# Attention, a routed expert layer and a gated layer on one core: slot numbers by a rounded quotient, more filler on TensorE in the router, the last two steps by rows, the last wait on SyncE

### What does this kernel compute?

```python
def _moe_ref(x, w_gate, w1, w2):              # x 1536 x 512, 8 experts, inner size 1024
    logits = x @ w_gate
    expert_idx = np.argmax(logits, axis=1)
    probs = softmax(logits)                   # shortened
    gate_w = probs[np.arange(N), expert_idx]
    for e in range(E):
        mask = expert_idx == e
        xe = x[mask]
        h = np.maximum(xe @ w1[e], 0.0)
        out[mask] = gate_w[mask, None] * (h @ w2[e])

def _moe2_ref(x, w_in, w_out):                # 512 -> 2048 -> 512
    h = x @ w_in
    sp = np.where(h > 20.0, h, np.log1p(np.exp(np.minimum(h, 20.0))))
    return (h * np.tanh(sp)) @ w_out
```

### Which lines change?

On VectorE the number of a token's block is now `place / 128` rounded to a whole number (by adding and subtracting 1.5 * 2^23), in place of comparisons with all the edges and a sum over them; the one-hot `in_slot` is a comparison with that number. The loop over the blocks of expert 0 on VectorE stands by itself and its bound is loaded ahead of the first split. TensorE gets other counts of filler transposes in the router. In the gated layer ScalarE's table load stands one chunk later and the chunks of `w_out` come one step earlier on ScalarE; GpSimd takes their low parts at steps 0, 0 and 3 in place of 1, 3 and 5. The products of the last two steps are ordered by output bank. SyncE, not GpSimd, waits for the output stores.

```diff
@@ -13,6 +13,7 @@
 
 P = 128
 BIG = 2.0 ** 100
+WHOLE = 1.5 * 2.0 ** 23
 
 
 class Head:
@@ -202,9 +203,8 @@
         first_pos = rb("first_pos", [P, E])
         pos = rb("pos", [P, E, NTT])
         place = rb("place", [P, NTT])
-        reach = rb("reach", [P, NTT, COLS + 1])
         in_slot = rb("in_slot", [P, NTT, COLS])
-        slots_in = rb("slots_in", [P, NTT])
+        block_of = rb("block_of", [P, NTT])
         lane = rb("lane", [P, NTT])
         at_lane = rb("at_lane", [P, NTT, P], F32R)
         tok_in = rb("tok_in", [P, NTT, COLS], F32R)
@@ -513,6 +513,7 @@
 
             for row in range(TT, NTT):
                 sp.dma_start(x[:, row, 0:DM + 1], y_rows[row * P:(row + 1) * P, 0:DM + 1]).then_inc(gathered[row], 16)
+            sp.wait_ge(stored, 16 * NTT)
 
         @block.gpsimd
         def _(pool):
@@ -678,8 +679,11 @@
             for c in range(KC + 1):
                 low_chunk(E + 1, 1, c)
             for s in range(STEPS):
-                if s in (1, 3, 5):
-                    low_chunk(E + 1, 1, KC + 1 + s // 2)
+                if s == 0:
+                    low_chunk(E + 1, 1, KC + 1)
+                    low_chunk(E + 1, 1, KC + 2)
+                if s == 3:
+                    low_chunk(E + 1, 1, KC + 3)
                 if s == GATES - 1:
                     pool.wait_ge(gathered[TT], 16)
                 if s >= FC2 and LAG + 1 <= s % FC2 < LAG + 1 + TT:
@@ -692,7 +696,6 @@
             scatter(row, acc_saved, row + 1)
             scatter(row + 1, acc_saved_act, 1)
             scatter(row + 2, acc_saved, row + 2)
-            pool.wait_ge(stored, 16 * NTT)
 
         @block.scalar
         def _(act):
@@ -866,8 +869,9 @@
             for a in (0, 2):
                 x2_high(0, a)
 
+            high(E + 1, 1, w_out, None, (EARLY,))
             nc.scalar.preload_act_table_set("natural_log_exp_and_others")
-            high(E + 1, 1, w_out, None, (EARLY,))
+            high(E + 1, 1, w_out, None, (KC,))
 
             for s in range(STEPS):
                 n, f = s // FC2, s % FC2
@@ -875,8 +879,8 @@
                 nc.scalar.activation(t_u[:], t_u[:], ACT.Exp).then_inc(u_exp, 1)
                 if turned_at(n, f) is not None:
                     x2_high(n + 1, turned_at(n, f))
-                if s + KC < CHUNKS:
-                    high(E + 1, 1, w_out, None, (s + KC,))
+                if s + KC + 1 < CHUNKS:
+                    high(E + 1, 1, w_out, None, (s + KC + 1,))
 
                 act.wait_ge(w_made, s + 1)
                 nc.scalar.activation(t_seed[s % 2][:], t_w[s % 2][:], ACT.Ln, bias=two[:]).then_inc(ln_made, 1)
@@ -1180,10 +1184,11 @@
             step(nc.vector.tensor_tensor(pos[:], seen[:], last(first_pos[:], NTT), ALU.add))
             step(nc.vector.tensor_tensor(pos[:], pos[:], hot[:], ALU.mult))
             step(nc.vector.reduce_sum(place[:], pos[:].rearrange("p e t -> p t e"), AX.X))
-            step(nc.vector.tensor_tensor(reach[:], last(place[:], COLS + 1), mid(edges[:], NTT), ALU.is_ge))
-            nc.vector.tensor_tensor(in_slot[:], reach[:, :, 0:COLS], reach[:, :, 1:], ALU.subtract)
-            step(nc.vector.reduce_sum(slots_in[:], reach[:, :, 1:], AX.X))
-            step(nc.vector.scalar_tensor_tensor(lane[:], slots_in[:], -float(P), place[:], ALU.mult, ALU.add))
+            step(nc.vector.tensor_scalar(block_of[:], place[:], 1.0 / P, -(P - 1) / (2.0 * P), ALU.mult, ALU.add))
+            step(nc.vector.tensor_scalar(block_of[:], block_of[:], WHOLE, WHOLE, ALU.add, ALU.subtract))
+            nc.vector.scalar_tensor_tensor(lane[:], block_of[:], -float(P), place[:], ALU.mult, ALU.add)
+            step(nc.vector.tensor_tensor(in_slot[:], mid(col_no[:, 0:COLS], NTT), last(block_of[:], COLS),
+                                         ALU.is_equal))
             dve.wait_ge(x_ready, NH)
             nc.vector.tensor_tensor(tok_in[:], in_slot[:], last(tok_no[:], COLS), ALU.mult).then_inc(lane_done, 1)
             for tt in range(0, NTT, 4):
@@ -1254,11 +1259,17 @@
                 dve.wait_ge(y_done, g + 1)
                 nc.vector.tensor_scalar(y_sb[:, 0:DM], ps_y[:], gate_now[:], None, ALU.mult).then_inc(y_saved, 1)
 
+            first_end = dve.value_load(table[0:1, 1:2], min_val=1, max_val=BLOCKS - 2)
             split_x(1, 1)
             dve.wait_ge(gate_full, 1)
             step(nc.vector.tensor_copy(slot_gate[:], ps_w[1][:, 1, 0:COLS]))
             step(nc.vector.tensor_tensor(slot_gate[:], ps_w[1][:, 1, COLS:2 * COLS], slot_gate[:], ALU.add))
-            over_blocks(dve, block_dve)
+            with dve.Fori(0, first_end) as g:
+                block_dve(g, 0, 0)
+            expert_blocks(dve, block_dve, 1, 1, 0)
+            with dve.Fori(1, E // 2) as ep:
+                for par in range(2):
+                    expert_blocks(dve, block_dve, ep * 2 + par, par, ep)
             total = dve.value_load(table[0:1, E:E + 1], min_val=1, max_val=BLOCKS - 2)
             dve.wait_ge(x_loaded, total * 16 + 16)
 
@@ -1615,16 +1626,19 @@
             for i in range(-2, NH + 1):
                 iteration(i)
 
-            keep_busy(17, ps_s[:, 1, :])
+            keep_busy(22, ps_s[:, 1, :])
             pe.wait_ge(hot_done, 1)
             nc.tensor.matmul(ps_o[:, 0, 0:E], below[:], hot_sum[:], start=True, stop=True)
             nc.tensor.matmul(ps_o[:, 0, E:2 * E], ones[:], hot_sum[:], start=True, stop=True).then_inc(rank_done, 1)
-            keep_busy(40, ps_s[:, 1, :])
+            keep_busy(36, ps_s[:, 1, :])
             for tt in range(NTT):
+                if tt in (4, 8):
+                    keep_busy(1, ps_s[:, 1, :])
                 pe.wait_ge(lane_done, tt // 4 + 2)
                 ins = nc.tensor.matmul(ps_s[:, 0, 0:COLS], at_lane[:, tt, :], tok_in[:, tt, :],
                                        start=(tt == 0), stop=(tt == NTT - 1))
             ins.then_inc(tok_full, 1)
+            keep_busy(6, ps_s[:, 1, :])
             pe.wait_ge(table_ready, 1)
             first_end = pe.value_load(table[0:1, 1:2], min_val=1, max_val=BLOCKS - 2)
             keep_busy(9, ps_s[:, 1, :])
@@ -1779,8 +1793,27 @@
                     turn_tile(n + 1, turned_at(n, f))
                 if s >= LAG:
                     down2(s - LAG)
-            for s in range(STEPS - LAG, STEPS):
+            for s in range(STEPS - LAG, STEPS - 2):
                 down2(s)
+
+            def down_rows(s, a):
+                f = s % FC2
+                cols, rows = slice((f % 2) * DM, (f % 2 + 1) * DM), slice(a * P, (a + 1) * P)
+                pe.wait_ge(gh_made, s + 1)
+                nc.tensor.matmul(ps_acc[a][:], g_hi[s % GATES][:, rows], w_hi[1][:, f // 2, cols],
+                                 start=False, stop=False)
+                nc.tensor.matmul(ps_acc[a][:], g_hi[s % GATES][:, rows], w_lo[1][:, f // 2, cols],
+                                 start=False, stop=False)
+                pe.wait_ge(g_ready, s + 1)
+                return nc.tensor.matmul(ps_acc[a][:], g_lo[s % GATES][:, rows], w_hi[1][:, f // 2, cols],
+                                        start=False, stop=(f == FC2 - 1))
+
+            down_rows(STEPS - 2, 0)
+            down_rows(STEPS - 2, 1)
+            down_rows(STEPS - 1, 0).then_inc(acc_full, 1)
+            down_rows(STEPS - 2, 2)
+            down_rows(STEPS - 1, 1).then_inc(acc_full, 1)
+            down_rows(STEPS - 1, 2).then_inc(acc_full, 1)
 
 
 _INS = ["v", "centroids", "moe_w_gate", "moe_w1", "moe_w2", "moe2_w_in", "moe2_w_out"]
```

### What did one profiled run look like?

One profiled execution on the slowest core, in us unless ns is written; L12 is line 12 of the kernel. 1 busy time (PEld: TensorE's weight loads), 2 busy tenths in 40 slices (PEclk: granted clock), 3 DMA queues, 4 the chain that ended last, 5 costly groups with the idle time before them and its releaser, 6 DMA issues. The chain is left out here.

```text
span 808.4 us, 12014 instructions
## 1 busy us (share of the span) xinstructions
PE 790.1 (98%) x4071; PEld 643.3 (80%) x4072; DVE 569.9 (70%) x1058; ACT 340.2 (42%) x510; POOL 403.2 (50%) x299
## 2 busy tenths in 40 slices
PE   8999999999999999999999999999999999999996
PEld 7677777777777668888888888788988998998994
DVE  6676767667676677445445454589998898988884
ACT  4343344344433442134444332364654554554452
POOL 4563456566650014889999776355223223322422
PEclk9999999999999997999999999999999999999999
DMA  6443433334420024878887667350000000000101
GB/s 170 115 100 106 122 86 105 85 105 108 121 57 13 20 105 109 268 240 262 272 261 251 215 208 235 126 174 1 0 1 33 8 1 6 34 1 1 40 0 40
DMA packets 51568, 84.94 MB, mean 105 GB/s; under 512 B 17088, under 2 KB 23232, under 8 KB 51520
## 3 DMA queue, kind: packets, MB, share of 16 engines
q1 hardware_dynamic: 33184, 37.20, 16.0%
q10 hardware_dynamic: 15856, 39.00, 15.2%
q0 software_dynamic: 2480, 8.13, 3.0%
HBM read 60.51 MB, written 10.49 MB: 88 GB/s over the span
## 5 line engine op out<-in xcount | busy, mean ns | idle before, releaser
L630 POOL TENSOR_TENSOR w_lo<-stage,w_hi 128x1024 fp32r<-128x1024 f32 x71 | 169.5, 2417 | 62.3 <-ACT w_hi L825 31.6
L689 POOL TENSOR_TENSOR g_lo<-t_g,g_hi 128x384 fp32r<-128x384 f32 x64 | 69.1, 1080 | 178.0 <-ACT g_hi L864 178.0
L1378 PE MATMUL ps_o<-probs,v 128*65 128x384 f32 x384 | 139.9, 486 | 0.0
L825 ACT CAST w_hi<-stage 128x1024 fp32r<-128x1024 f32 x70 | 73.1, 1050 | 146.0 <-POOL w_lo L630 61.5
L754 ACT ACTIVATE probs<-ps_s 128x768 f32<-128x768 f32 x96 | 77.8, 811 | 121.1 <-PE ps_s L1367 121.1
L972 DVE TENSOR_REDUCE row_max<-ps_w 128x1 f32<-128x768 f32 x92 | 87.6, 954 | 42.5 <-PE ps_w L1439 42.1
L1741 PE MATMUL ps_in<-x_hi,w_hi 128*128 128x384 f32 x256 | 84.5, 338 | 0.8 <-DVE x_hi L1309 0.8
L1741 PE MATMUL ps_in<-x_lo,w_hi 128*128 128x384 f32 x256 | 84.5, 338 | 0.1
L1741 PE MATMUL ps_in<-x_hi,w_lo 128*128 128x384 f32 x256 | 84.4, 337 | 0.0
L1378 PEld LDWEIGHTS ps_o<-probs,v 128*65 128x65 f32 x384 | 50.2, 137 | 38.7 <-issue 35.8
L1757 PE MATMUL ps_acc<-w_hi,g_hi 128*128 128x512 f32 x192 | 77.4, 403 | 3.1 <-ACT g_hi L864 1.7
(11 more groups left out here) (251 smaller groups left out, 1660.8 us busy)
## 6 DMA issues: line engine op xcount, KB each, us to landing
stage<-in_moe_w_dram ACTq DMA_DIRECT2D x56, 512.0 KB, 4.3
zkq<-in_kq_dram SPq DMA_DIRECT2D x16, 384.0 KB, 3.4
q<-k SPq DMA_DIRECT2D x30, 192.0 KB, 3.3
x_in<-xb SPq DMA_DIRECT2D x17, 256.0 KB, 4.4
y_rows<-y_sb SPq DMA_DIRECT2D x16, 256.5 KB, 4.0
stage<-in_moe_w_dram SPq DMA_DIRECT2D x8, 512.0 KB, 4.6
stage<-in_moe_w_in_dram ACTq DMA_DIRECT2D x8, 512.0 KB, 4.2
stage<-in_moe_w_out_dram ACTq DMA_DIRECT2D x8, 512.0 KB, 5.0
```

What stands on the lines that cost most here:

```text
L630: nc.gpsimd.tensor_tensor(w_lo[par][:, c, :], stage[:, c % STAGES, :], w_hi[par][:, c, :].bitcast(F32), ALU.subtract).then_inc(w_ready, 1)
L689: nc.gpsimd.tensor_tensor(g_lo[s % GATES][:], t_g[:], g_hi[s % GATES][:].bitcast(F32), ALU.subtract).then_inc(g_ready, 1)
L825: nc.scalar.copy(w_hi[par][:, c, :], stage[:, c % STAGES, :]).then_inc(w_hi_done, 1)
L1378: ins = nc.tensor.matmul(ps_o[0:D + 1, a, 0:HALF], v1[h % 3][:, j, 0:D + 1], probs[j % 2][:, a * HALF:(a + 1) * HALF], start=(j == 0), sto ...
```

### How long did it take before?

| what | value |
|---|---|
| time, median of 3 runs | 808.93 us (808.65 to 810.62) |
| the profiled execution | 810.12 us, its span 808.4 us |
| TensorE busy | 790.1 us, 98% of the span |
| VectorE, ScalarE, GpSimd busy | 569.9, 340.2, 403.2 us |
| granted TensorE clock, 304 to 312 us | 1.00 |
| granted TensorE clock, 314 to 324 us | 0.50 in each microsecond |
| granted TensorE clock, 326 to 780 us | 1.00 |
| TensorE busy, 350 to 516 us | 166.0 of 166.0 us |
| DMA of `xb`, 310 to 325 us, issue to landing | 3.5 / 5.2 / 6.0 us (least, median, most); 4.8 median of the gathers alone |

### Did it help?

Change in run time: -0.25%.

The changed kernel takes 807.50 us (median of 15 executions, 805.54 to 808.74), the kernel before 809.45 us (15 executions, 807.98 to 811.11). The ratio is 0.9975, with a 95% interval of 0.9967 to 0.9983: faster by about 2 us, half of what was forecast, though inside the stated range. The profiled execution took 807.74 us and its span is 806.0 us; before, 808.4.

What follows compares the result with a forecast made beforehand. TensorE was taken to set the time where the change acts, its queue having only small gaps from 314 to 516 us. Router 3.1, last stage 0.5 and tail 0.5 sum to 4.1 us: 804.8 us, range 802.6 to 808.2.

Steps and rivals of the forecast that it cites:

- the gated layer: Last stage: TensorE waits 1.11 us for `g_hi` after a VectorE step beside GpSimd's weight split; moving the splits returns 0.5 us.
- the order of the last products: Tail: row tile 0 is complete three products earlier relative to the last `g_lo`, about 0.4 us, and the three scatters follow.
- the wait on SyncE: Tail: moving the wait for the output stores to SyncE was taken as 0.1 us.
- the router term: Router to first expert products: 3.4 us from shorter chain, earlier and faster transposes and faster `first_up`, less 0.3; net 3.1.
- The shorter chain on VectorE: Router: four VectorE steps from `reach` to `lane`, 1.42 us, get replacements of about 1.0, saving 0.4 us.
- If the filler keeps the full clock: Router: transposes start about 1.4 us earlier (0.4 shift included), take 0.5 less, and `first_up`'s twelve products lose about 1.5.
- The 0.3 us that the forecast took off again: Router: the second block's rows, loaded only once the gathers are issued, may be waited for, returning 0.3 us.
- The rival named ahead of the result: First gather's wait idles TensorE; clock halved ten us into expert products, some 2.5 us net loss, about 810; slower given 0.04.

### Why the direction was right and the size wrong

The forecast was 804.8 us, 4.1 us less than before: 3.1 from the router, 0.5 from the gated layer, 0.4 from the order of the last products and 0.1 from the wait on SyncE. The change brought 2 us (807.50 us, ratio 0.9975, 0.9967 to 0.9983). **The main cause of the 2 us is the wait for the output stores on SyncE:** that edit alone took the kernel from 809.36 to 807.87 us, and from the start of the last scatter to the end are 4.3 us in every trace with it, 5.8 without. **The step that failed is the router term:** with the whole router part undone and the rest of the change kept, the ratio was 0.9973 (0.9962 to 0.9983), no worse than with it, so that the part gave nothing on average, within about 1 us. That the time still fell inside the stated range is luck: 1.5 us from the end of the kernel, forecast as 0.1, stood in for part of the router's missing 3.

**1. The shorter chain on VectorE: right.** The forecast was 0.4 us: four steps that take 1.42 us should take about 1.0. They take 0.93 (309.59 to 310.52). From the last head's logit products to the token numbers VectorE needs 11.34 us before (302.25 to 313.59) and 10.87 after (302.57 to 313.44): 0.47 us.

**2. "If the filler keeps the full clock", the transposes start 1.4 us earlier and take 0.5 less, and the first twelve expert products lose 1.5 us: wrong behind the transposes.** The first half of it came about: the gate product took 1.52 us, not 2.73, the first transposes started at 317.68 with the landing of the gather, not 319.16, and took 0.66 us, not 1.06. But what follows was taken as a fixed distance behind the transposes. Two rows of the kernel before show that distance, VectorE's split and the thirteenth expert product:

```profile
320.26 0.69 DVE L1224 CAST xt_hi<-ps_x 128x512 fp32r<-128x512 f32 x1 [1.06 <-PE ps_x L1647]
...
325.31 0.40 PE L1669 MATMUL ps_h<-w_hi,xt_hi 128*128 128x512 f32 x1
```

Before, VectorE waited 1.06 us for the transposes and split at once; after, VectorE was the late one. Its queue is in order, and its tables for the output rows, ending at 319.04, and a load stand in front of the split. Counted from the logit products, the split came 0.75 us earlier (17.26 us, 18.01 before), where the forecast needs 1.9, and TensorE waited 1.42 us for it (all waits of TensorE in this stretch of the changed kernel, by engine and line waited for: total, times, longest):

```profile
PE ps_h L1673 <- DVE xt_hi L1229: 1.4, 1, 1.4
PE ps_w L1647 <- DVE gate_in L1208: 0.4, 1, 0.4
PE ps_x L1661 <- DMA xb<-x_rows,slot_tok: 0.2, 1, 0.2
```

The twelve products then took 4.95 us, where the forecast needs 2.8 and the kernel before took 4.30. The forecast counted 3.4 us up to there. Of these 1.15 were missing at the split and 2.15 in the products, which leaves 0.1 us, as the traces have it (23.06 to 22.95 us). The 0.3 us that the forecast took off again, for a wait for the second block's rows, did not come up: TensorE waits for them in none of these traces, not even at full clock.

**3. A cost that the forecast left out: the loop bound's load.** The change loads the loop bound of expert 0 on VectorE in front of the first split, and the forecast has no term for it. In the changed kernel VectorE no longer waited for TensorE, so its 0.78 us lay on the path. With the load put back behind the split, all else as changed, the split came 0.85 us earlier, right behind the tables, TensorE's wait for it was 0.46 us, not 1.42, and the time was 805.80 us, ratio 0.9960 (0.9947 to 0.9973), not 0.9975. The two intervals overlap, so the times alone do not show the gain; the delay of the split, 0.85 us, is shown by the traces.

**4. The clock: the rival named ahead of the result came true in part.** The rival had the wait for the first gather become a real idle stretch, with the clock falling there and staying halved for ten microseconds into the expert products. The wait for the gather was 0.18 us. Yet the clock did fall right behind it, at 318.3 us in the changed kernel's trace, and came back after 325, so that it was low for nearly all of the twelve first products of the expert stage: 6.8 us, not ten. They took 4.95 us, against 4.30 before and 2.91 in the kernel whose fillers cover every wait of TensorE in the router. The rival's price was too high; its own figures do not agree either, for 2.5 us more than 808.93 are 811.4, not about 810.

The low clock lay later with the new fillers. By the granted clock of each microsecond, in the four traces with the old counts it fell 11.6 to 14.4 us behind the last head's logit products, in the changed kernel and in the one with the load put back 15.7 and 16.1 us behind them, and in the two with still more fillers not at all in the router. So the new fillers went with a low clock on the first expert products in place of the router's small work. These are one execution each, and executions of one kernel differ in this; that the fillers cause the shift is likely and not shown. What TensorE did before the fall are waits of 0.36 and 0.18 us, the twelve small token products, the twelve small gate products and filler transposes; the long wait of 1.42 us began after the fall. With 16 more fillers over that wait the kernel took 805.70 us, ratio 0.9961 (0.9948 to 0.9974).

The stretch from the last head's logit products to the thirteenth expert product, in all eight traces, beside the time for which the clock was low inside it (where in the stretch it was low differs, and each row is one execution):

| kernel | clock low, us | stretch, us |
|---|---|---|
| before | 10.2 | 23.06 |
| router undone, rest of the change kept | 6.8 | 22.00 |
| before, with the wait on SyncE | 3.4 | 20.72 |
| changed | 6.8 | 22.95 |
| changed, old filler counts | 6.8 | 21.82 |
| changed, load put back | 3.4 | 21.10 |
| changed, 16 more fillers behind the transposes | 0 | 20.92 |
| changed, fillers at all three places | 0 | 20.91 |

At 6.8 us of low clock the old router is faster than the changed one by 0.95 us, and with 3.4 us it is faster (20.72 us) than the changed one is with more fillers and at full clock (20.91). So a clock held up would not have saved the forecast: even then the stretch takes 20.91 us, 2.15 less than in the trace before and not 3.1, and the old router was quicker still in one of its executions, in which it met less of the low clock.

The Trainium skill, in "TensorE: Matmul & The Clock Gate", section "What's actually happening", says that the hardware's watch over TensorE's activity is free-running and is not reset when a kernel starts. The runs here are in line with it: the same kernel ended at 805.5 us with a mean clock of 0.998 and at 808.7 us with 0.992.

How large the fillers' own share is stays open: with the old counts alone the changed kernel took 807.27 us, ratio 0.9977 (0.9969 to 0.9986), which is neither clearly slower nor the same.

**5. The gated layer and the last products: right in sum.** The forecast was 0.5 and 0.4 us. The profiles show 0.87 us from the first to the last product of `up2` and 0.27 us from there to the last scatter. Over both stretches the two traces with the old order need 279.25 and 279.30 us, the six with the new one 278.09 to 278.66: 0.6 to 1.2 us. Of the 0.87 us only 0.42 lie where the splits were moved, in the first ten steps (36.58 us before, 36.16 after, 36.15 to 36.19 in the other five traces): the forecast's 0.5 was right. The rest lies in later steps, where TensorE waits for VectorE to copy a finished bank: 1.4 us in all before, 0.8 after, but 1.7 in the trace with the router undone, where the whole `up2` stretch was hardly shorter than before (266.2 us, 266.3 before). No edit was meant for these waits, and what sets them stays open.

The first wait for the high part of the gate did not go away; it grew from 1.11 to 1.48 us and came one step sooner (536.80, not 539.99), because VectorE's step beside GpSimd's weight split took 2.24 us instead of 0.55, and a new wait of 0.46 us stands ahead of it. At the start of the seventh step the changed kernel is 0.77 us behind (19.55 us in, 18.78 before), at the start of the eleventh 0.42 us ahead. The gain lies between: before, two splits ran beside VectorE there, each followed by a stop of TensorE (0.32 and 0.30 us as waits, and slower products around them); after, one split is left there, and no stop follows it. The Trainium skill, in "SBUF — State Buffer", section "SBUF: two separate sides", says that VectorE and GpSimd share one pair of ports as an exclusive lock: where a VectorE operation with two inputs from SBUF meets a GpSimd operation that reads SBUF, the one that starts first holds the pair for its whole instruction and the other stands still. The trace agrees: GpSimd's split ran from 532.27 for 2.39 us, and VectorE's step with both inputs from SBUF, started at 532.83, ended 0.4 us after it, while the step before it, with one input from PSUM, took its usual 0.56 us beside the same split.

**6. The wait on SyncE: right in direction, fifteen times too small.** The forecast was 0.1 us, with no row behind it. The trace before had the number to ask about: the last scatter started at 802.64 and stores land 2.9 us after issue (median), yet the span ended at 808.4. By this estimate that is 2.9 us after the landing. The edit alone shows that half of these 2.9 us came from the wait's standing on GpSimd. What GpSimd does in that time no run here shows.

In all: 1.5 + 0.9 + 0.3 from the end and the gated layer, 0.1 from the router, less 0.3 us that the attention happened to be longer, make the 2.4 us between the two traces.

### What carries over to other kernels?

When an edit lets TensorE arrive earlier, look at the other engine's queue at that point before counting the gain: if the partner's work stands in order ahead of the hand-over, the gain becomes a wait. Price every instruction that an edit puts into such a queue, a register load too, even where the engine used to be idle. In these traces fillers that stopped short of the first real product went with a low clock on dearer work, and fillers up to it with none; one trace of a kernel whose clock varies from execution to execution is no verdict on either. Measure the last microseconds too: which engine waits for the final stores was worth more here than everything done in the router.

### What did the runs show of the hardware?

- A load of one register from SBUF on VectorE cost 0.78 us in its queue, in three traces alike; it is not counted as busy and shows only as "issue". Without it there the split starts 0.85 us earlier.
- From the start of GpSimd's last scatter to the end of the program are 5.8 us if GpSimd waits for the stores, 4.3 us if SyncE does; the landing takes 2.9 us from issue (median) in both.
- TensorE's clock fell from 2.4 to 1.2 GHz after waits of 0.36 and 0.18 us between small products and fillers, and stayed low for 6.8 us; with those waits and the one of 1.42 us filled, the one trace shows it at 2.4 GHz from 300 to 780 us.
- One and the same kernel spread over 3.2 us with its mean granted clock (0.992 to 1.00), more than the whole change was worth; so did the kernel before (3.1 us).
